# The first transfer of queries and keys of an attention and two feed-forwards, cut at other columns

### What does this kernel compute?

```python
def _attn_ref(q, k, v, n_global, n_local):
    scores = scale * np.matmul(q, k.transpose(0, 1, 3, 2))
    rel = pos[:, None] - pos[None, :]
    is_global = pos[None, :] < int(n_global)
    is_local = (rel >= 0) & (rel < int(n_local))
    keep = is_global | is_local
    ...
    scores = np.where(keep, scores + bias[None, :, :, :], -1000000000.0)
    a = softmax(scores)                     # exp(x - max), over the row's sum + 1e-9
    return np.matmul(a, v)
def _moe_ref(x, w_in, w_out, a, b):         # 512 -> 2048 -> 512
    h = x @ w_in
    g = (a0 + a1*h + a2*h**2 + a3*h**3) / (1 + |b0|*|h| + |b1|*h**2 + 1e-6)
    return g @ w_out
def _moe2_ref(x, w_in, w_out, g_ln):        # 512 -> 1024 -> 512
    h = x @ w_in
    solu = h * softmax(h)
    return (layer_norm(solu) * g_ln) @ w_out
```

### What was edited?

Before, the queries and keys of units 0 to 2 come in four transfers: queries of units 0 and 1 (128 KB), their keys (columns 0 to 383, 192 KB), the queries of unit 2 (64 KB), its keys (128 KB). The first two count for `first_loaded`, on which unit 0 waits; unit 2 waits for the others. After, they come in three: the queries of units 0 to 2 (192 KB), the keys of unit 0 (columns 0 to 127, 64 KB), the keys of units 1 and 2 (columns 128 to 639, 256 KB). Unit 0 waits for the first two, and unit 1 for the third. `loaded_qk` gives the counts that belong to this.

```diff
+    def loaded_qk(b, half, pair_no):
+
+        return 32 * (pair_no + 1) - (0 if b or half else 16)
+
@@ in the program of SyncE
         def load_first_qk():
 
-            for part, loaded in ((slice(0, 2), first_loaded), (slice(2, 3), qk_loaded[0][0])):
-                q_part = slice(part.start * P, part.stop * P)
-                k_part = slice(max(WIN * part.start - P, 0), WIN * part.stop - P)
-                sp.dma_start(q_sb[0][:, q_part], q_t[0, 0][:, q_part]).then_inc(loaded, 16)
-                sp.dma_start(k_sb[0][:, k_part], k_win[0, 0][:, k_part]).then_inc(loaded, 16)
+            own, rest = slice(0, P), slice(P, K_COLS[0].stop)
+            sp.dma_start(q_sb[0][:, Q_COLS[0]], q_t[0, 0][:, Q_COLS[0]]).then_inc(first_loaded, 16)
+            sp.dma_start(k_sb[0][:, own], k_win[0, 0][:, own]).then_inc(first_loaded, 16)
+            sp.dma_start(k_sb[0][:, rest], k_win[0, 0][:, rest]).then_inc(qk_loaded[0][0], 16)
@@ in the programs of SyncE and GpSimd, in the branch that these counts do not take
-                    sp.wait_ge(qk_loaded[b][half], 32)
+                    sp.wait_ge(qk_loaded[b][half], loaded_qk(b, half, 0))
@@ in the program of TensorE, attend_scores(n)
             if n == 0:
                 pe.wait_ge(first_loaded, 32)
-            if i % 3 == 0 and n or n == 2:
-                pe.wait_ge(qk_loaded[b][i // 3], 32 * pr + 32)
+            if i % 3 == 0 and n or n == 1:
+                pe.wait_ge(qk_loaded[b][i // 3], loaded_qk(b, i // 3, pr))
```

More of the change, by code:

```diff
@@ L456, in _ @@
                 for half in range(2):
-                    pool.wait_ge(qk_loaded[b][half], 32)
+                    pool.wait_ge(qk_loaded[b][half], loaded_qk(b, half, 0))
                 pool.wait_ge(v_loaded[b], 16)
```

### What did one profiled run look like?

The page is one execution under the profiler, slowest core; times in us unless marked ns, Lnnn a source line. Parts: engine busy times, 40 slices in busy tenths (PEclk is TensorE's granted clock), DMA queues, the critical chain, the costliest instruction groups (busy, mean ns, idle before and its releaser), DMA issues.

```text
span 471.0 us, 7456 instructions
## 1 busy us (share of the span) xinstructions
PE 462.9 (98%) x2734; PEld 379.4 (81%) x2734; DVE 397.5 (84%) x728; ACT 287.3 (61%) x500; POOL 92.1 (20%) x159
## 2 busy tenths in 40 slices
PE   7899999999999999999999999999999999999997
PEld 5677778778888888888888888888888888888887
DVE  6999988999999979898989899999588889675770
ACT  6999997756666566455555655554445645654451
POOL 5989950000000000000000000000193043010100
PEclk9999999999999999999999999999999999999999
DMA  8999865000000000000023433330500000011011
GB/s 304 351 353 329 313 235 182 1 0 1 0 1 0 0 1 1 1 0 0 2 89 94 152 92 91 111 106 29 180 0 24 22 24 24 0 46 45 1 45 47
DMA packets 13719, 38.79 MB, mean 82 GB/s; under 512 B 1776, under 2 KB 4464, under 8 KB 12528
## 3 DMA queue, kind: packets, MB, share of 16 engines
q1 hardware_dynamic: 11808, 32.45, 19.2%
q0 software_dynamic: 1296, 5.24, 3.8%
q10 hardware_dynamic: 576, 0.60, 0.4%
HBM read 35.13 MB, written 3.15 MB: 81 GB/s over the span
## 4 chain that ended last, share of the span: by engine, by line
PE 90%; DVE 6%; ACT 2%; DMA 1%; issue 0%; SPq 0%; DVEq 0%
PE ps L1572 8%; PE ps L1571 8%; PE ps L1570 8%; PE ps L1500 8%; PE ps L1502 8%; PE ps L1501 8%; PE ps L1635 4%; PE ps L1637 4%; PE ps L1463 4%; PE ps L1636 4%; PE ps L1426 4%; PE ps L1444 3%; PE ps L1645 3%; PE ps L1643 3%; PE ps L1644 3%; PE ps L1617 2%
## 5 line engine op out<-in xcount | busy, mean ns | idle before, releaser
L1500 PE MATMUL ps<-tok_hi,bank_a_hi 128*128 128x512 f32 x192 | 75.3, 392 | 0.8 <-DVE poly L1117 0.6
L1570 PE MATMUL ps<-gate_hi,bank_b_hi 128*128 128x512 f32 x192 | 74.8, 389 | 0.2 <-issue 0.2
L1502 PE MATMUL ps<-tok_hi,bank_a_lo 128*128 128x512 f32 x192 | 74.8, 389 | 0.0
L1501 PE MATMUL ps<-tok_lo,bank_a_hi 128*128 128x512 f32 x192 | 74.7, 389 | 0.0
L1571 PE MATMUL ps<-gate_lo,bank_b_hi 128*128 128x512 f32 x192 | 74.7, 389 | 0.0
L1572 PE MATMUL ps<-gate_hi,bank_b_lo 128*128 128x512 f32 x192 | 74.7, 389 | 0.0
L657 ACT ACTIVATE quad<-ps 128x1024 f32<-128x1024 f32 x23 | 23.7, 1029 | 51.2 <-DVE rest L1131 51.2
L582 ACT ACTIVATE probs<-negs,small 128x256 f32<-128x256 f32 (+1 forms) x96 | 45.9, 483 | 0.7 <-DVE small L953 0.4
L487 POOL TENSOR_SCALAR probs<-probs,small 128x256 f32<-128x256 f32 (+1 forms) x96 | 43.8, 472 | 9.4 <-DVE small L964 9.4
L1500 PEld LDWEIGHTS ps<-tok_hi,bank_a_hi 128*128 128x128 f32 x192 | 36.0, 188 | 9.3 <-DVE poly L1117 1.4
L660 ACT ACTIVATE absh<-ps,small 128x1024 f32<-128x1024 f32 x23 | 25.6, 1114 | 29.1 <-PE ps L1572 29.1
(11 more groups left out here) (175 smaller groups left out, 1013.3 us busy)
## 6 DMA issues: line engine op xcount, KB each, us to landing
v_sb<-in_v_win SPq DMA_DIRECT2D x8, 704.0 KB, 6.1
bank_a_raw<-in_w_in SPq DMA_DIRECT2D x4, 1024.0 KB, 8.3
bank_b_raw<-in_w_out SPq DMA_DIRECT2D x4, 1024.0 KB, 8.2
out_dram<-out_sb SPq DMA_DIRECT2D x11, 256.0 KB, 2.0
q_sb<-in_q_t SPq DMA_DIRECT2D x14, 192.0 KB, 4.6
k_sb<-in_k_win SPq DMA_DIRECT2D x7, 384.0 KB, 7.0
k_sb<-in_k_win SPq DMA_DIRECT2D x7, 320.0 KB, 5.1
bank_a_raw<-in_w_in SPq DMA_DIRECT2D x8, 256.0 KB, 2.7
```

The source lines that it names most:

```text
L1500: pe.matmul(banks(bank, 1), bank_a_hi[:, f, ws], x_hi, start=(k == 0), stop=False)
L1501: pe.matmul(banks(bank, 1), bank_a_hi[:, f, ws], x_lo, start=False, stop=False)
L1502: mm = pe.matmul(banks(bank, 1), bank_a_lo[:, f, ws], x_hi, start=False, stop=(k == KT - 1))
L1570: pe.matmul(banks(4 + k, 1), bank_b_hi[:, f, ws], g_hi, start=first, stop=False)
```

### How long did it take before?

| | us |
|---|---|
| median of 3 runs | 473.94 |
| lowest and highest | 472.77, 474.53 |
| the profiled execution's own time | 472.8 |
| its span in the profile | 471.0 |
| TensorE busy (share of the span) | 462.9 (98%) |
| VectorE busy | 397.5 (84%) |
| ScalarE busy | 287.3 (61%) |
| GpSimd busy | 92.1 (20%) |

### What did the forecast say?

The prediction took the first 7 us, keys' transfer over scores to ScalarE's exponentials, as the bound. A 0.1 us gain from unit 0 and a later unit 1 (7.1 instead of 6.86) summed to +0.25 us: 474.1 us, range 472.7 to 475.5.

### Did it help?

About level: a run takes 0.42% more time than it did.

The kernel after takes 475.56 us (median of 9 runs, 475.04 to 476.55) against 473.94 us before (472.75 to 474.90). The ratio is 1.0042, with a 95% interval of 1.0027 to 1.0057: slower by 2.0 us of 473.94 (1.3 to 2.7). Ratios here are those of the mean times; the two medians lie 1.6 us apart. The forecast was 474.1 us, with a range of 472.7 to 475.5.

A forecast was written before the change was run, and what follows sets the result against it.

The forecast's parts named there:

- The step that failed: First 7 us: the keys of units 1 and 2, in the third transfer, were to land at perhaps 6.0 us.
- the sum: First 7 us: small gain from unit 0 against unit 1 reaching ScalarE at 7.1 instead of 6.86 us; +0.25 us in all.
- What bounds the stretch: First 7 us: waits run from the keys' transfer over scores to ScalarE's exponentials, which move the end one for one.
- An early unit 0 gains 0.1 us at most: Start of unit 0: at most about 0.35 us of its earlier scores reaches ScalarE; 0.1 us was counted.
- The third transfer lands at 6.0 us: Keys of units 1 and 2: before's last landing, 6.4 us, becomes perhaps 6.0 through one fewer issue and fewer rows.
- Unit 1's scores take 0.57 us: TensorE on unit 1: half of the 1.14 us that two wide units take, before some 0.45 us on VectorE.
- TensorE's branch between units 1 and 2 costs nothing: The branch, before hidden in 0.84 us of idle time, is about covered by ScalarE's work on unit 1.
- The wait moved to unit 1 costs 0.25 us: Unit 1 waits for the third transfer, so ScalarE gets it at 7.1 instead of 6.86 us; sum +0.25 us.
- The way to slower: Transfer shares engines with ScalarE's queue and lands at 6.8 us, branch adds 0.4, later loads come worse: about 475.5 us.

### Why was the prediction wrong?

The main cause of the 2.0 us lost: the transfer that holds the keys of units 1 and 2 (256 KB in rows of 2 KB) lands at 7.4 to 7.8 us beside ScalarE's transfers, and unit 1, which before had its keys at 4.55 us, waits for it. ScalarE then reaches unit 1 at 8.78 us instead of 6.86, and what it ends later the whole kernel ends later. With ScalarE's transfers of keys and queries put behind the others on SyncE's queue, the same cut and the same waits took 473.19 us, the time of the kernel before (ratio 0.9998, interval 0.9989 to 1.0007), and the transfer landed at 5.58 us.

The step that failed is the landing of the third transfer: the forecast put it at 6.0 us, and it was 7.52. The time, 475.56 us, lies 0.06 us above the range, and the change of 0.42% is within the 0.5% that had been given a chance of 0.93; but the sum had +0.25 us where 2.0 were measured.

Point by point:

- **What bounds the stretch: right.** The chain from the keys over the scores to ScalarE's exponentials sets the end, and what delays the exponentials comes out at the end one for one. Those of the first seven units end 2.63 us later in the changed kernel (15.37 against 12.74), and the spans differ by 2.7. In 15 of the 16 other traces of this case the two differences to the first trace of before agree within 0.15 us. The one that does not, the kernel before with three more matmuls between units 1 and 2, has its clock at half between 13.9 and 17.3 us.
- **An early unit 0 gains 0.1 us at most: right.** TensorE began it at 4.34 us instead of 4.69, but at its slow pace the scores were done at 5.14 against about 5.18, and VectorE, which had its bias and its flag ahead, began them at 6.08. With unit 0 made to wait for all keys as well, the kernel took 475.74 us, beside 475.37 for the changed kernel (ratios 1.0052 and 1.0046 to before, overlapping nearly whole). VectorE even began later than before, by 0.34 us, because the counts that the bias is made from landed later; that was not in the sum.
- **The third transfer lands at 6.0 us: wrong, and the step that failed.** The sum took the landing of before's last transfer, 6.4 us, and took some off for one issue fewer and fewer rows. Measured: 7.52. The one row that was carried over belonged to another form of transfer, with rows of 1 KB. With the transfer divided by columns into rows of 1 KB again, the same keys landed at 6.14 and 6.95 us; divided by partitions, with rows still of 2 KB, at 6.3 and 7.90. With ScalarE's keys in rows of 1 KB instead of 3 KB the transfer landed at 6.70. Each is one trace, but six traces with both long forms lie at 7.39 to 7.77, so the long rows of both queues together go with the late landing. What is late is a small part: of the 16 counts that a transfer gives, 13 or 14 stand by 6.5 us in those six traces, and the other two or three are missing for up to another 1.3 us. In the first trace of the changed kernel the last eight rows of each of the two transfers run in turn without a gap, one of 2 KB (84 ns) and one of 3 KB (121 ns), from 5.54 to 7.13 us. That reads as one DMA engine that started late and had to move both transfers' rows, each waiting for the other's; by these durations, as an estimate, eight rows of 2 KB alone would take 0.7 us and not 1.6. Why it started late stays open. Lack of bandwidth does not explain it: with batch 1's loads held back, the share of DMA time that was busy fell to 0.26 between 5.50 and 5.75 us, and the transfer still landed only at 7.39. The Trainium skill says, in "DMA: Bandwidth & Descriptors", section "Issuing engines are not separate DMA queues", that transfers started by different engines run on the same 16 DMA engines and interleave. The traces agree: 5.58 us without ScalarE's transfers beside it, 7.52 with them. The same page's section "Queues, rings and completion order" says that a transfer's semaphore is written only behind all earlier writes of that DMA engine, those of other queues too. The traces are in line with it, as the two queues' long transfers land together (7.52 and 7.77 in the changed kernel, 6.41 and 6.10 before), but no run tests it.
- **Unit 1's scores take 0.57 us: undersized.** The sum had no term for TensorE's pace. The first trace of the changed kernel has 0.73 us for unit 1, and then 2.10 us for the eight matmuls of units 4 and 5, where the eight of units 2 and 3 took 1.14 us before. In the second, the first twelve took 2.92 us. In the first trace the granted clock stands at 0.50, which is 1.2 GHz, between 9 and 12 us, behind an idle 2.43 us from 5.14 on:

```profile
9.00:12.00 3.00, 2.93 (x16) 1.87 (x16) 1.76 (x14) 2.84 (x12) 1.15 (x3) 0.50 1.00 415
```

  (The third number from the end is the granted clock.) What this adds is smaller than it looks: with ten more matmuls on a scratch tile in the gap, which add nothing to the result, the pace stayed normal (414 against 536 ns). The exponentials ended 0.44 us earlier (14.93 against 15.37), and the kernel took 475.39 us, a ratio of 1.0035 with an interval that overlaps that of the changed kernel. The two ratios differ by 0.5 us, which is not clear of their intervals; the share of the pace in the 2.0 us stays open.
- **TensorE's branch between units 1 and 2 costs nothing: right.** TensorE's matmuls run from 7.56 us on for 5.25 us in one piece, over that branch.
- **The wait moved to unit 1 costs 0.25 us: mis-sized even with the old transfers.** With the four transfers of before and only the wait moved, the kernel took 474.30 us (ratio 1.0023, 1.1 us, with an interval of 0.6 to 1.6). ScalarE reached unit 1 at 8.37 us, since the last transfer landed at 6.59 and unit 1's scores took 1.25 us at the slow pace. So about half of the measured loss is the moved wait, and about half comes with the later landing of the new transfer; the intervals do not size the halves closer.
- **The way to slower was named and priced too low.** The text had the transfer landing at 6.8 us by sharing with ScalarE's queue, for 475.5 us. The sharing was right; the landing was 0.7 us later still. That its 475.5 us come so near the measured 475.56 is partly luck: the 0.4 us for the branch, which it counts, did not show.
- **The time before was taken from one trace.** The kernel before has times near 472.8 and near 474.1. The trace that was read is of the first kind; a second trace, at 474.07, has the same landing (6.50 against 6.41) but 636 ns a score matmul instead of 397, and its exponentials end 1.20 us later. The profile shows a granted clock of 1.00 there, and of the top tenth in every slice of the first trace, but the trace's first clock record stands at 10.10 us in the one and at 4.70 in the other. Up to it the matmuls are slow in both: 631 ns and then 376 for the scores in the second, 421 ns for the warm-up matmuls in the first. The Trainium skill says, in "TensorE: Matmul & The Clock Gate", Part 1, that the moment at which the clock rises varies from run to run of one kernel; these two traces agree, 4.70 against 10.10 us.

### What carries over to other kernels?

A transfer's landing is not carried over from another one of the same total bytes: the length of its rows and the long transfers of the other queue moved it by 1 to 2 us here, and it was two or three of its 16 counts that were late, in one run with most of the DMA engines' time idle. Before a wait is cut finer for the first consumer, look at what its own engine waits for (here the bias chain and a flag), and at who inherits the longer transfer; the second consumer started 1.9 us later so that TensorE could start the first 0.35 us earlier, which VectorE had no use for. Where one trace of the kernel before is all there is, its durations are one draw, and a spread of 1.3 us in its times should be looked for in them.

### What did the runs show of the hardware?

- Two DMA queues side by side with rows of 2 and 3 KB: both transfers landed at 7.5 and 7.8 us. With rows of 1 KB on the first queue (that transfer divided in two) they landed at 6.95 and 6.31, with rows of 1 KB on the second the first landed at 6.70, and alone at 5.58.
- A transfer lands with its last part: 14 of the 16 counts of the 256 KB stood by 6.08 us, the last at 7.52. On that last part rows of 2 KB (84 ns) and of 3 KB (121 ns) of the two queues ran in turn from 5.54 to 7.13 us.
- A transfer can be outstanding while the DMA engines stand mostly idle (busy share 0.44 and 0.26 in the two quarters of a microsecond up to 5.75 us, landing at 7.39).
- The 2 KB of counts, first on their own queue, landed after 2.4 us beside 128 KB of queries in rows of 1 KB on the other queue and after 2.6 to 2.8 us beside 192 KB in rows of 1.5 KB. VectorE's work on them moved from 3.13 to 3.47 us with it.
- The profile shows a granted clock of 1.00 where the trace has no record of the clock yet. Matmuls of 64x256 in float32 took 631 ns up to the first record at 10.10 us and 376 behind it. The durations have to be read beside the clock.
- In all 17 traces TensorE began slow, with 421 ns a warm-up matmul of 128x128 against 275 later, and the first clock record of one unchanged kernel stood at 4.70 us in one execution and at 10.10 in another.
